# An ELU written as two ScalarE passes and one VectorE instruction, in a Fourier filter with two feed-forward layers

**Profiler page.** The page is one execution under the profiler, slowest core; times in us unless marked ns, Lnnn a source line. Parts: engine busy times, 40 slices in busy tenths (PEclk is TensorE's granted clock), DMA queues, the critical chain, the costliest instruction groups (busy, mean ns, idle before and its releaser), DMA issues.

```text
span 1140.4 us, 13322 instructions
## 1 busy us (share of the span) xinstructions
PE 1122.0 (98%) x4848; PEld 895.4 (79%) x4848; DVE 800.4 (70%) x1044; ACT 658.3 (58%) x981; POOL 285.5 (25%) x228
## 2 busy tenths in 40 slices
PE   9999989999999999999999999999999999999998
PEld 4656668888888888888877788888888888888886
DVE  6767387877877877877889876756666566665654
ACT  0211356666666666666666766666666665666654
POOL 4653561202201201101267741112013013020000
PEclk9999989999999999999999999999999999999999
DMA  9768400100100100201211301001001001000000
GB/s 256 222 205 258 145 27 1 37 37 1 37 37 1 55 19 1 73 1 35 76 38 37 110 1 37 37 1 37 37 1 37 37 1 37 37 1 1 37 1 36
DMA packets 29360, 59.29 MB, mean 52 GB/s; under 512 B 3344, under 2 KB 19344, under 8 KB 29296
## 3 DMA queue, kind: packets, MB, share of 16 engines
q1 hardware_dynamic: 29296, 58.46, 15.6%
HBM read 39.94 MB, written 18.51 MB: 51 GB/s over the span
## 4 chain that ended last, share of the span: by engine, by line
PE 86%; DVE 6%; DMA 3%; POOL 2%; ACT 2%; issue 1%; SPq 0%; ACTq 0%
PE ps L388 43%; PE ps L378 12%; PE ps L377 12%; PE ps L379 12%; DVE e L597 3%; DMA f_ring<-f_dev 2%; DVE e L595 2%; PE ps L320 1%; DVE g_lo L602 1%; PE ps L328 1%; PE ps L336 1%; PE ps L337 1%; PE ps L345 1%; PE ps L351 1%; ACT e L477 1%
## 5 line engine op out<-in xcount | busy, mean ns | idle before, releaser
L602 DVE TENSOR_TENSOR g_lo<-e,g_hi 128x502 fp32r<-128x502 f32 (+1 forms) x288 | 259.0, 926 | 126.7 <-ACT g_hi L505 126.4
L377 PE MATMUL ps<-op_hi,w_hi 128*128 128x502 f32 x672 | 262.7, 391 | 3.0 <-ACT ps L500 2.2
L378 PE MATMUL ps<-op_hi,w_lo 128*128 128x502 f32 x672 | 262.6, 391 | 0.0
L379 PE MATMUL ps<-op_lo,w_hi 128*128 128x502 f32 x672 | 261.8, 390 | 0.0
L388 PE MATMUL ps<-g_hi,w_hi 128*128 128x502 f32 x768 | 238.3, 391 | 3.8 <-ACT g_hi L505 3.8
L388 PE MATMUL ps<-g_lo,w_hi 128*128 128x502 f32 x768 | 238.1, 391 | 2.0 <-DVE g_lo L602 1.9
L388 PE MATMUL ps<-g_hi,w_lo 128*128 128x502 f32 x768 | 238.6, 392 | 0.0
L667 POOL TENSOR_TENSOR op_lo<-xr,op_hi 128x1004 fp32r<-128x1004 f32 (+1 forms) x48 | 83.5, 1742 | 580.8 <-ACT op_hi L462 580.8
L388 PEld LDWEIGHTS ps<-g_hi,w_hi 128*128 128x128 f32 x768 | 144.6, 189 | 36.3 <-ACT g_hi L505 6.5
L388 PEld LDWEIGHTS ps<-g_lo,w_hi 128*128 128x128 f32 x768 | 144.5, 189 | 35.9 <-DVE g_lo L602 5.0
L388 PEld LDWEIGHTS ps<-g_hi,w_lo 128*128 128x128 f32 x768 | 144.8, 189 | 30.4
(11 more groups left out here) (51 smaller groups left out, 1175.3 us busy)
## 6 DMA issues: line engine op xcount, KB each, us to landing
f_ring<-f_dev SPq DMA_DIRECT2D x32, 384.0 KB, 5.1
xr<-y SPq DMA_DIRECT2D x48, 251.0 KB, 3.6
w_raw<-w_dev SPq DMA_DIRECT2D x32, 256.0 KB, 3.6
y<-ystage SPq DMA_DIRECT2D x12, 502.0 KB, 2.8
out_dev<-ystage SPq DMA_DIRECT2D x12, 502.0 KB, 2.8
x_ring<-x_dev SPq DMA_DIRECT2D x15, 384.0 KB, 6.0
y<-ystage SPq DMA_DIRECT2D x24, 235.0 KB, 2.3
x_ring<-x_dev SPq DMA_DIRECT2D x2, 192.0 KB, 3.0
```

Of the source, the lines that this page charges most:

```text
L377: pe.matmul(out, w_hi[p][:, cols], hi, start=start, stop=False, skip_group_check=True)
L378: pe.matmul(out, w_lo[p][:, cols], hi, start=False, stop=False, skip_group_check=True)
L379: pe.matmul(out, w_hi[p][:, cols], lo, start=False, stop=True, skip_group_check=True).then_inc(done, 1)
L602: return dve.tensor_tensor(g_lo[:, tiles, :], e[:, tiles, :], f32(g_hi[:, tiles, :]), ALU.subtract)
```

**Timings so far.**

- time, median of 3: 1144.46 us (1141.3 to 1145.99)
- the profiled execution: 1142.57 us, its span 1140.4 us
- busy, of the span: TensorE 98%, VectorE 70%, ScalarE 58%, GpSimd 25%
- clip of layer 1 (line 595), 128x502, x144 with the larger shape: 601 ns mean
- second pass of layer 2 (line 599), 128x502 and 128x1004: 674 and 1237 ns
- ScalarE table loads: one, 1283 ns

**Reference program.**

```python
X = np.fft.rfft(x, axis=1)                    # x: 2 x 3008 x 256
y = np.fft.irfft(X * (filt_r + 1j * filt_i)[None], n=3008, axis=1)
x = y.reshape(6016, 256)
h = x @ moe_w_in                              # 256 -> 2048
g = np.where(h > 0.0, h, np.exp(np.minimum(h, 0.0)) - 1.0)
x = g @ moe_w_out                             # 2048 -> 256
h = x @ moe2_w_in
x = (h * np.clip(h + 3.0, 0.0, 6.0) / 6.0) @ moe2_w_out
```

**Modification.** In layer 1, for the three pieces of a step (tile 11, tiles 21 and 22 together, tile 12), ScalarE computed exp(h), and VectorE min(exp(h), 1) - 1 and then the maximum with h. Now ScalarE computes r = relu(-h), waits for that write, and computes exp(-r) in place; VectorE computes (e - 1) max h in one instruction. Layer 2 is unchanged.

```diff
-            def first_act(u, dst, src, ready):
+            def first_act(u, dst, src, negated, ready):
                 if u < NS * PAIRS:
-                    act.activation(dst, src, ACT.Exp).then_inc(ready, 1)
+                    act.activation(dst, src, ACT.Relu, scale=-1.0).then_inc(negated, 1)
+                    act.wait_ge(negated, u + 1)
+                    act.activation(dst, dst, ACT.Exp, scale=-1.0).then_inc(ready, 1)
                 else:
                     act.activation(dst, src, ACT.Relu, bias=3.0).then_inc(ready, 1)
...
-            def second_act(u, src, ap, clipped, ready, done):
+            def second_act(u, src, ap, ready, done):
                 dve.wait_ge(ready, u + 1)
                 if u < NS * PAIRS:
-                    dve.tensor_scalar(ap, ap, 1.0, -1.0, ALU.min, ALU.add).then_inc(clipped, 1)
-                    dve.wait_ge(clipped, u + 1)
-                    dve.tensor_tensor(ap, src, ap, ALU.max).then_inc(done, 1)
+                    dve.scalar_tensor_tensor(ap, ap, -1.0, src, ALU.add, ALU.max).then_inc(done, 1)
                 else:
                     dve.scalar_tensor_tensor(ap, ap, 6.0, src, ALU.min, ALU.mult).then_inc(done, 1)
```

More of the change, by code:

```diff
@@ L183, in build @@
         e11_ready, e12_ready, epair_ready = sem("e11_ready"), sem("e12_ready"), sem("epair_ready")
-        clip11, clip12, clippair = sem("clip11"), sem("clip12"), sem("clippair")
+        neg11, neg12, negpair = sem("neg11"), sem("neg12"), sem("negpair")
         m11_done, m12_done, mpair_done = sem("m11_done"), sem("m12_done"), sem("mpair_done")
@@ L521, in _ @@
                         act.wait_ge(lo11, u)
-                    first_act(u, e[:, TILE11, :], bank(BANK_B), e11_ready)
+                    first_act(u, e[:, TILE11, :], bank(BANK_B), neg11, e11_ready)
                 if u < NU and s + 1 < 2 * NS and PREP_AT <= p < PREP_AT + NOP:
@@ L538, in _ @@
                         act.wait_ge(lopair, u)
-                    first_act(u, e[:, TILE21:TILE22 + 1, :], h2[:], epair_ready)
+                    first_act(u, e[:, TILE21:TILE22 + 1, :], h2[:], negpair, epair_ready)
                 if p == 0 and u:
@@ L546, in _ @@
                         act.wait_ge(lo12, u)
-                    first_act(u, e[:, TILE12, :], bank(BANK_C), e12_ready)
+                    first_act(u, e[:, TILE12, :], bank(BANK_C), neg12, e12_ready)
                 if p == 0 and u:
@@ L612, in _ @@
                     break
-                second_act(u, bank(BANK_B), e[:, TILE11, :], clip11, e11_ready, m11_done)
+                second_act(u, bank(BANK_B), e[:, TILE11, :], e11_ready, m11_done)
                 dve.wait_ge(p5_done, u + 1)
@@ L620, in _ @@
                 low(TILE11).then_inc(lo11, 1)
-                second_act(u, h2[:], e[:, TILE21:TILE22 + 1, :], clippair, epair_ready, mpair_done)
-                second_act(u, bank(BANK_C), e[:, TILE12, :], clip12, e12_ready, m12_done)
+                second_act(u, h2[:], e[:, TILE21:TILE22 + 1, :], epair_ready, mpair_done)
+                second_act(u, bank(BANK_C), e[:, TILE12, :], e12_ready, m12_done)
         @block.gpsimd
```

**Estimate beforehand.** TensorE was taken to bound steady layer-1 steps at 10.2 us, a loop through ScalarE and VectorE the change of layers. Sum: 1144.5 + 1.5 (superblock starts) - 3 (change of layers) = 1143 us, range 1138.5 to 1148.

**Effect.** The edit hardly moved the run time (-0.42%).

| | before | after |
|---|---|---|
| median of 20 executions | 1143.13 us (1140.27 to 1145.99) | 1138.19 us (1135.85 to 1141.1) |
| ratio | | 0.9958, 95% interval 0.9948 to 0.9967 |
| profiled execution, its span | 1142.57, 1140.4 us | 1139.65, 1137.8 us |
| busy: VectorE, ScalarE | 800.4, 658.3 us | 723.5, 760.1 us |

A forecast was written before the change was run, and what follows sets the result against it.

The forecast's parts named there:

- Steady steps: Layer 1 steps paced by TensorE at 10.2 us: ScalarE's 8.4 to 9.4 us still fits, so no change.
- Change of layers: 600 to 710 us: fused instruction removes 1.4 us, second pass adds 1.0; about 0.5 us in six steps, 3 us saved.
- Superblock starts: First step of each of five superblocks: two evacuations push ScalarE to 10.4 us; 0.3 us stall each, 1.5 us in all.
- The danger that was named: ScalarE falls behind by 2 us at each of five superblock starts, giving 1153 us; slower given 0.08.
- The rival account: From the experiments, not the prediction: VectorE relieved everywhere by 1.5 us a step is the gain; no chance given.

**Why the prediction was wrong.**

The forecast was 1143 us, 1138.5 to 1148, most likely within 0.5%. The change did stay within 0.5% (-0.42%), but the time, 1138.19 us, lies 0.3 us below the range, and the forecast change of -1.5 us was -4.9. The sum also started from 1144.5 us, the median of three executions, where the median of twenty is 1143.13: of the 4.8 us between forecast and time, 1.4 are this starting value and 3.4 are the change. From 1143.1 us the same working would have given a range that holds the time, but by luck, as its terms were off.

The main cause of the outcome: in the steps where GpSimd works on weights, a loop through ScalarE and VectorE was longer than the 10.2 us that TensorE needs for its 45 matmuls, and one VectorE instruction in place of two shortened it from 11.3 to 10.5 us. With the new form in those 9 of layer 1's 48 steps alone the kernel ran 0.69% faster (0.48 to 0.90), with it in the other 39 alone 0.19% slower. With GpSimd's work on layer 2's weights cut down, the eight steps at the change of layers took 81.99 us in the old form and 81.88 in the new, where with the whole work they took 87.36 and 82.45.

- Steady steps unchanged, since 8.4 to 9.4 us of ScalarE work fit into 10.2: right. Away from superblock starts and weight steps they took 10.2 us as before, and no second table load came.
- Change of layers, 3 us saved: right place and direction, mis-sized. The eight steps went from 87.36 to 82.45 us, 4.9 saved. The term that failed is what the fused instruction saves: it was taken as the clip's 1.4 us, with the fused instruction as long as the drawn-out maximum, 2.6 us. But those durations were mostly waiting for GpSimd, and two instructions waited twice. For the pair (tiles 21 and 22 together, 128x1004), clip and maximum took 3.9 to 4.1 us in each of the six steps; the fused instruction took 1.37 to 1.39 us in three of them and 2.47 to 2.48 in the other three, by the moment at which it came. That is 2.1 us less on the average; the second pass's 1.0 us and 0.2 us at another tile stand against it. Measured from cast to cast of the pair, six steps went from 67.96 to 63.15 us, 0.8 us a step, where 0.5 was forecast.
- Start of layer 1: left out of the sum, the largest single term missed. The new form took 82.6, 82.7 and 82.7 us for the first eight steps in three executions; the old form took 85.0 us in two and 87.0 in the third. The last is the profile of before, in which GpSimd, released by the load of a weight, began its sums 5.0 us after the layer's first bank copy, where it began 3.6 to 3.7 us after it in the other two; ScalarE waited 2.63 us for these sums (0.7 to 0.9 in the others), and the first step was 1.8 us longer than theirs. So about 2.3 us go with the form; the rest, up to 4.4, is read from these rows as a late load and was not tested.
- Superblock starts (every eighth step, where ScalarE also evacuates two output tiles), 0.3 us of stall each, 1.5 in all: right place and reason, too small. Five times about 0.5 us, 2.4 us in all, because ScalarE had no idle time from its first pass over the pair to the bank copy for which TensorE waits.

With the measured terms the sum is +2.4 - 4.9 - 2.3 = -4.8 us, against -4.9 measured. It comes so close with 2.3 for the start of layer 1; with the 4.4 of the profile of before it would be -6.9. The danger that was named, ScalarE behind by 2 us at each of the five starts, did not come: ScalarE's bank copy, for which TensorE waits, came 1.4 us late, 0.9 of that was made up within two steps, and 0.5 stayed lost.

The rival account, that less work on VectorE is what pays, is refuted twice: by the new form in the 39 steps, and by a kernel with the fused instruction and one ScalarE pass, in which the 34 steps from the second superblock to the last weight stretch took 348.38 us against 348.49. That it is the number of instructions that take turns with GpSimd, and the moment at which they come, is shown by the pair's durations: 3.9 to 4.1 us as two instructions beside GpSimd's weight work, 1.9 us as two with that work cut down, and as one 1.2 us with it cut down and 1.4 to 2.7 us beside it. Which of GpSimd's instructions matter, sums or low parts, was not separated. Nor was GpSimd's work on the two weights at the start of layer 1 cut down. There the pair took 1.32 + 2.59 us before and 2.44 us after, beside the same instructions of GpSimd; that the mechanism is the same rests on this likeness.

**What to carry to other kernels.**

Here a duration that was twice the usual for its shape was a wait, not a cost. Find whose instruction ended shortly before its end, and count such waits by instructions, not by elements. An engine off the path took a full extra pass at no cost in steady steps; look for the steps with irregular extra work (an evacuation, a cast), and for every stretch that has the same mix of work as the one you found, not only the most visible. Where a trade pays in some steps and costs in others, choose the form by step: that gave 0.69% (0.48 to 0.90) where the uniform change gave 0.42% (0.33 to 0.52).

**What the runs showed of the hardware.**

VectorE and GpSimd delay each other both ways and by whole instructions. GpSimd's second low part of 704 columns took 2.14 us before, 2.68 us in the changed kernel where the fused instruction took 1.39, and 1.70 us in the kernel that kept clip and maximum beside two ScalarE passes. The clip, with one operand in SBUF, waited as the maximum with two did: 2.15 us in that kernel, where it takes 0.68 with GpSimd's weight work cut down. VectorE instructions that read PSUM and one operand in SBUF kept their 0.66 to 0.68 us beside GpSimd in all timelines read.

At the start of layer 1 the profile of before also shows a lower clock. TensorE had waited twice for over 2 us (2.19 and 2.42 us), and the window around the second wait reads

```profile
150.00:160.00 10.00, 8.27 (x26) 6.72 (x27) 8.42 (x11) 6.53 (x9) 6.35 (x6) 0.66 0.00 0
```

a granted clock of 0.66; its chain of waits has matmuls 0.42 us apart there, the 1.2 GHz level, where 0.23 is usual. In the profile after, with waits of 1.74 and 0.27 us, the same window reads

```profile
150.00:160.00 10.00, 7.92 (x33) 5.98 (x33) 7.52 (x8) 8.26 (x14) 6.13 (x6) 1.00 0.00 0
```

This goes with the execution as well as with the kernel. From 134 to 180 us the clock was 0.93 in the profile of before and 0.96 in those of the three other kernels with clip and maximum there. With the fused instruction it was 1.00 in three profiles and 0.96 in the fourth, the changed kernel with GpSimd's work on layer 2's weights cut down. The first eight steps took 82.7 us there, where the kernel before with the same cut took 85.0 us at the same clock, so the clock is not what separates the two forms.
